# Delta-rule attention in 64-token chunks, two batches packed into one 128-row unit, four correction sweeps instead of six

## The edit

A unit now holds 64 tokens of two batches: rows 0 to 63 are batch hf-group 0 (batches 0, 1) and rows 64 to 127 the other (batches 2, 3). L is block diagonal with two 64-row blocks (the mask `upper` has its off-diagonal block set to zero). The number of jobs stays 12, but all of them are consecutive chunks of the same 32 sequences, so each job reads the state that the one before it wrote. REFINE falls from 6 to 4, and the steps of the dropped sweeps leave the lists; nothing else in the lists moves. The matmuls that touch the state become more and narrower. `u` gets one column block for each of the two batches, zero outside its own rows. Layout lambdas, loads and stores follow.

```diff
@@ sizes @@
-    NC = S // C
-    N = B * H
+    W = 64
+    AB = C // W
+    JOBS = S // W
+    NC = JOBS // 2
+    HG = B // AB
+    U = HG * H
+    N = 2 * U
...
-    REFINE = C // LB + 2
+    REFINE = W // LB + 2
...
-        u = sb("a_u", [C, N, DP], F32)
+        u = sb("a_u", [C, U, AB, DP], F32)
...
@@ load_k, load_v and load_q likewise @@
-                for b in range(HG * hf, HG * hf + HG):
-                    sp.dma_start(k_raw[:, gs(b), :], k[b, :, bass.ds(c * C, C), :].rearrange("h p d -> p h d")
-                                 ).then_inc(sh[hf]["k_in"], 16)
+                for ab in range(AB):
+                    sp.dma_start(k_raw[rows(ab), hs(hf), :], k[batches(ab), :, bass.ds(token(hf, c), W), :]
+                                 .rearrange("b h t d -> t (b h) d")).then_inc(sh[hf]["k_in"], 16)
@@ store_y @@
-                    for r in range(2):
-                        sp.dma_start(xT.rearrange("(h p d) t -> h d p t", d=D, h=2)[r, :, :, bass.ds(c * C + g * S, C)],
-                                     y_T[DP * r:DP * r + D, :, g, :]).then_inc(sh[hf][f"y_stored{i}"], 16)
+                    for ab in range(AB):
+                        for r in range(2):
+                            sp.dma_start(xT.rearrange("(p r d) t -> r d p t", d=D, r=2)
+                                         [r, :, :, bass.ds((HG * ab + i) * S + token(hf, c), W)],
+                                         y_T[DP * r:DP * r + D, :, g, rows(ab)]).then_inc(sh[hf][f"y_stored{i}"], 16)
@@ gpsimd, start @@
-            for padded in (q_raw, kn, kx, u):
+            for padded in (q_raw, kn, kx):
                 nc.gpsimd.memset(padded[:, :, D:DP], 0.0).then_inc(s["made"], 1)
-            gp.wait_ge(s["made"], 13)
+            nc.gpsimd.memset(u[:, :, :, :], 0.0).then_inc(s["made"], 1)
+            nc.gpsimd.memset(upper[0:W, W:C], 0.0).then_inc(s["made"], 1)
+            gp.wait_ge(s["made"], 14)
@@ scalar, update_out @@
-                    nc.scalar.activation(u[:, gs(HG * hf + i), 0:D], heads(d_bank(i)[:, 0:H * D], D), ACT.Copy
-                                         ).then_inc(sg["d_out"][i], 1)
+                    for ab in range(AB):
...
@@ vector @@
-            dve.wait_ge(s["made"], 9)
+            dve.wait_ge(s["made"], 14)
...
-                    got = heads(d_bank(i)[:, 0:HP * DP], DP)
+                    got = d_bank(i)[:, :].rearrange("c (p a d) -> c p a d", a=AB, d=DP)
                     for r in range(2):
                         at = slice(DP * r, DP * r + DP)
-                        own = slice(DP * r, DP * r + D)
-                        last = nc.vector.tensor_tensor(state[at, gp2(g), own], state[at, gp2(g), own],
-                                                       got[at, :, 0:D], ALU.add)
+                        own = state[at, i * HP:(i + 1) * HP, :, DP * r:DP * r + D]
+                        last = nc.vector.tensor_tensor(own, own, got[at, :, :, 0:D], ALU.add)
@@ tensor, state_read @@
-                    pe.wait_ge(sg["state"][i], count("state", job, 1, 2))
+                    pe.wait_ge(sg["state"][i], count("state", job, 1, 1))
...
-                        last = nc.tensor.matmul(sum_bank(i)[:, p, :, :].rearrange("c r d -> c (r d)"),
-                                                kbqT[:, g * HP + p, 0, :], state[:, g * HP + p, :], start=p == 0, stop=True,
-                                                skip_group_check=True)
+                        for ab in range(AB):
+                            last = nc.tensor.matmul(sum_bank(i)[rows(ab), 2 * p:2 * p + 2, 0:D], kbqT[:, g * HP + p, 0, rows(ab)],
+                                                    heads(state[:, i * HP + p, ab, :], DP)[:, :, 0:D], start=p == 0, stop=True,
+                                                    skip_group_check=True)
@@ tensor, old_output @@
-                        nc.tensor.matmul(y_bank(i)[:, p, :], state[:, g * HP + p, :], kbqT[:, g * HP + p, 1, :],
-                                         start=p == 0, stop=False, skip_group_check=True)
+                        for ab in range(AB):
+                            for r in range(2):
+                                at = slice(DP * r, DP * r + DP)
+                                nc.tensor.matmul(y_bank(i)[at, p, rows(ab)], state[:, i * HP + p, ab, at],
+                                                 kbqT[:, g * HP + p, 1, rows(ab)], start=p == 0 and ab == 0, stop=False,
+                                                 skip_group_check=True)
@@ tensor, state_change @@
-                            last = nc.tensor.matmul(d_bank(i)[DP * r:DP * r + DP, p * DP:p * DP + D], kn[:, g * H + 2 * p + r, :],
-                                                    u[:, g * H + HP * r + p, 0:D], start=True, stop=True)
+                            change = heads(d_bank(i)[DP * r:DP * r + DP, p * AB * DP:(p + 1) * AB * DP], DP)
+                            last = nc.tensor.matmul(change[:, :, 0:D], kn[:, g * H + 2 * p + r, :], u[:, i * H + 2 * p + r, :, 0:D],
+                                                    start=True, stop=True)
@@ tensor, new_output @@
-                            h = g * H + HP * r + p
-                            last = nc.tensor.matmul(y_bank(i)[DP * r:DP * r + DP, p, :], u[:, h, :], p_T[:, h, :],
-                                                    start=False, stop=True, skip_group_check=True)
+                            for ab in range(AB):
+                                last = nc.tensor.matmul(y_bank(i)[DP * r:DP * r + DP, p, rows(ab)], u[:, i * H + 2 * p + r, ab, :],
+                                                        p_T[:, g * H + 2 * p + r, rows(ab)], start=False, stop=True,
+                                                        skip_group_check=True)
@@ tensor, the first half of a phase, without its dropped steps @@
                 small_step(prep, 0, 0)
                 correction(solve, 1, 0)
                 small_step(prep, 0, 1)
-                correction(solve, 0, 2)
                 gather(solve, 1, 0)
                 small_step(prep, 1, 0)
-                gather(solve, 0, 2)
                 off_transposes(prep, 0)
                 small_step(prep, 0, 2)
                 small_step(prep, 1, 1)
                 correction(solve, 1, 1)
-                correction(solve, 0, 3)
+                correction(solve, 0, 2)
                 small_step(prep, 0, 3)
                 small_step(prep, 1, 2)
                 gather(solve, 1, 1)
                 small_step(prep, 0, 4)
                 small_step(prep, 1, 3)
-                gather(solve, 0, 3)
-                correction(solve, 1, 2)
                 small_step(prep, 1, 4)
                 small_step(prep, 0, 5)
                 off_transposes(prep, 1)
-                correction(solve, 0, 4)
-                gather(solve, 1, 2)
                 small_step(prep, 0, 6)
                 small_step(prep, 1, 5)
-                gather(solve, 0, 4)
+                gather(solve, 0, 2)
                 sum_of_deltas(solve, 0)
...
```

More of the change, by code:

```diff
@@ L78, in delta_rule_attention @@
         t_large_x = l_small
-        state = sb("a_state", [C, N // 2, C], F32)
-        y_T = sb("a_y_T", [C, HP, B, C], F32)
+        state = sb("a_state", [C, U // 2, AB, C], F32)
+        y_T = sb("a_y_T", [C, HP, 2 * HG, C], F32)
         prep_bank = [ctx.enter_context(nc.psum_tensor(f"a_prep{n}", [C, 512], F32)) for n in range(4)]
@@ L91, in delta_rule_attention @@
                         d_out=REFINE, kv_mm=1, state=1, y_mm=1, y_out=1)
-        jobs_before = dict(norm_step=1, vb=2, kb=2, trans_mm=1, l_lo=1, off_out=1, large_out=1, rb=2, kv_mm=2, state=2, y_out=1)
+        jobs_before = dict(norm_step=1, vb=2, kb=2, trans_mm=1, l_lo=1, off_out=1, large_out=1, rb=2, kv_mm=2, state=1, y_out=1)
         s = {n: sem("a_" + n) for n in once}
@@ L108, in delta_rule_attention @@
         hs = lambda hf: slice(hf * HG * H, (hf + 1) * HG * H)
[L109 to L113, removed]
+        us = lambda i: slice(i * H, (i + 1) * H)
+        rows = lambda ab: slice(W * ab, W * (ab + 1))
+        per_unit = lambda m, g: m[:, gs(g)].unsqueeze(2).to_broadcast([C, H, D])
+        two = lambda m: m.rearrange("c (p r) n -> c r p n", r=2)
         heads = lambda m, n: m.rearrange("p (h n) -> p h n", n=n)
@@ L138, in load_v @@
             def load_v(hf, c):
-                for b in range(HG * hf, HG * hf + HG):
-                    sp.dma_start(v_raw[:, gs(b), :], v[b, :, bass.ds(c * C, C), :].rearrange("h p d -> p h d")
-                                 ).then_inc(sh[hf]["v_in"], 16)
+                for ab in range(AB):
+                    sp.dma_start(v_raw[rows(ab), hs(hf), :], v[batches(ab), :, bass.ds(token(hf, c), W), :]
+                                 .rearrange("b h t d -> t (b h) d")).then_inc(sh[hf]["v_in"], 16)
@@ L143, in load_q @@
             def load_q(hf, c):
-                for b in range(HG * hf, HG * hf + HG):
-                    for r in range(2):
[L146 to L150, removed]
```

(44 more changed lines are left out.)

79 lines of the change are left out of this document (36 added, 43 removed).

## The computation

```python
batch, n_heads, seq, head_dim = (4, 8, 768, 48)          # float32
def _attn_ref(q, k, v, beta):
    k_n = k / (np.linalg.norm(k, axis=-1, keepdims=True) + 1e-06)
    state = np.zeros((B, H, D, D), dtype=np.float32)
    for t in range(S):
        kt, vt, bt = (k_n[:, :, t], v[:, :, t], beta[:, :, t, None])
        y[:, :, t] = np.einsum('bhd,bhde->bhe', q[:, :, t], state)
        v_old = np.einsum('bhde,bhd->bhe', state, kt)
        state = state + bt[:, :, :, None] * np.einsum('bhd,bhe->bhde', kt, vt - v_old)
x = _moe2_ref(_moe_ref(attention output as [3072 tokens, 384]))
```

## Where the time went without the edit

| what | value |
|---|---|
| median of three runs (lowest to highest) | 1055.18 us (1055.18 to 1058.17) |
| span of the profiled execution | 1057.6 us |
| TensorE (PE) busy, share of the span | 1002.4 us, 95% |
| VectorE (DVE), ScalarE (ACT), GpSimd (POOL) busy | 575.1, 494.1, 332.4 us |
| last evacuation of the attention begins | 383.43 us |
| identity-weight matmuls of the small steps (L728), 60 to 300 us | 117, 14 to a phase: 28.7 us a phase |
| first squares of the keys on POOL begin | 6.02 us, right behind the fillings of q_raw, kn, kx and u |
| granted PE clock, 25 to 60 us, and 60 to 380 us | 0.76, 1.00 |

### One profiled run, no edit

The page is one execution under the profiler, slowest core; times in us unless marked ns, Lnnn a source line. Parts: engine busy times, 40 slices in busy tenths (PEclk is TensorE's granted clock), DMA queues, the critical chain, the costliest instruction groups (busy, mean ns, idle before and its releaser), DMA issues.

```text
span 1057.6 us, 26808 instructions
## 1 busy us (share of the span) xinstructions
PE 1002.4 (95%) x10997; PEld 867.3 (82%) x10997; DVE 575.1 (54%) x1067; ACT 494.1 (47%) x1007; POOL 332.4 (31%) x300
## 2 busy tenths in 40 slices
PE   3799999999999849999999999999999999999997
PEld 3699998999999737887878878878786988898986
DVE  3576777777677627544343443433456355554555
ACT  2566666666666425433343333433335343343333
POOL 4655665556655400020020100200204612231223
PEclk9699999999999988999999999999999999999999
DMA  6323332333320026010010100100117055225532
GB/s 148 67 60 83 73 65 63 73 83 83 82 69 18 18 91 215 10 60 1 1 59 0 59 0 0 59 0 0 60 49 250 2 179 178 87 94 179 179 119 90
DMA packets 135818, 79.51 MB, mean 75 GB/s; under 512 B 78840, under 2 KB 126464, under 8 KB 135712
## 3 DMA queue, kind: packets, MB, share of 16 engines
q1 hardware_dynamic: 133312, 73.27, 24.4%
q10 hardware_dynamic: 2400, 4.72, 1.2%
HBM read 63.03 MB, written 14.94 MB: 74 GB/s over the span
## 4 chain that ended last, share of the span: by engine, by line
PE 57%; DVE 2%; ACT 2%; issue 1%; DMA 1%; DVEq 0%; ACTq 0%; SPq 0%
PE m_out L1544 29%; PE m_hid L1544 27%; ACT m_x_f L1243 1%; DVE m_act_r L1442 1%; PE m_out L1564 1%; DMA m_raw<-in_moe_w_in_dram 1%; DVE m_ex_lo L1458 1%; PE m_out L1574 0%; DVE m_g_lo L1445 0%; ACT m_g_hi L1226 0%; ACT m_act_r L1223 0%; DVE m_early_weights L1463 0%; ACT m_early_weights L1262 0%; ACTq L1245 0%; ACT m_early_weights L1259 0%
## 5 line engine op out<-in xcount | busy, mean ns | idle before, releaser
L1442 DVE SCALAR_TENSOR_TENSOR m_act_r<-m_act_r,m_sb_col 128x512 f32<-128x512 f32 x96 | 81.0, 844 | 137.5 <-ACT m_act_r L1223 137.3
L1172 POOL TENSOR_TENSOR m_early_weights<-m_raw,m_early_weights 128x384 fp32r<-128x384 f32 x64 | 71.0, 1113 | 220.7 <-ACT m_early_weights L1259 220.2
L1158 POOL TENSOR_TENSOR m_sq<-m_x_f 128x512 f32<-128x512 f32 x18 | 20.1, 1132 | 324.7 <-ACT m_x_f L1243 323.9
L1223 ACT ACTIVATE m_act_r<-m_hid 128x512 f32<-128x512 f32 x96 | 57.1, 595 | 135.3 <-PE m_hid L1544 135.3
L1226 ACT ACTIVATE m_g_hi<-m_act_r,m_sb_col 128x512 fp32r<-128x512 f32 x96 | 69.6, 725 | 101.8 <-DVE m_act_r L1442 101.8
L1544 PE MATMUL m_out<-m_early_weights,m_g_hi 128*128 128x384 f32 x448 | 115.5, 339 | 0.0
L1445 DVE SCALAR_TENSOR_TENSOR m_g_lo<-m_act_r,m_sb_col,m_g_hi 128x512 fp32r<-128x512 f32 x96 | 72.2, 752 | 76.1 <-ACT m_g_hi L1226 76.1
L1544 PE MATMUL m_hid<-m_x_hi,m_early_weights 128*128 128x512 f32 x288 | 97.8, 401 | 15.2 <-DVE m_x_lo L1331 15.2
L1544 PE MATMUL m_hid<-m_ex_hi,m_early_weights 128*128 128x512 f32 x336 | 111.2, 392 | 0.9 <-DVE m_ex_lo L1458 0.9
L583 DVE TENSOR_TENSOR a_resid_b<-a_vb,a_solve 128x384 bf16<-128x384 f32 x144 | 78.2, 552 | 54.4 <-PE a_solve L810 31.9
L1544 PE MATMUL m_out<-m_g_hi,m_early_weights 128*128 128x512 f32 x288 | 97.1, 391 | 1.1 <-DVE m_g_lo L1445 1.1
(11 more groups left out here) (212 smaller groups left out, 2392.8 us busy)
## 6 DMA issues: line engine op xcount, KB each, us to landing
m_raw<-in_moe_w_dram SPq DMA_DIRECT2D x64, 384.0 KB, 7.0
a_b_rows<-in_beta_dram SPq DMA_DIRECT2D x48, 128.0 KB, 3.2
m_x_raw<-x2T_scratch SPq DMA_DIRECT2D x8, 768.0 KB, 4.6
out_dram<-m_acc SPq DMA_DIRECT2D x7, 768.0 KB, 3.6
a_k_raw<-in_k_dram SPq DMA_DIRECT2D x24, 192.0 KB, 3.3
a_q_raw<-in_q_dram SPq DMA_DIRECT2D x48, 96.0 KB, 2.8
a_v_raw<-in_v_dram SPq DMA_DIRECT2D x24, 192.0 KB, 4.0
xT_scratch<-a_y_T SPq DMA_DIRECT2D x48, 96.0 KB, 2.1
```

The costliest lines, as they stand in the source:

```text
L1158: nc.gpsimd.tensor_tensor(sq[:, min(k, 1), :], x2_f[:, k, :], x2_f[:, k, :], ALU.mult).then_inc(s["x2_sq"], 1)
L1172: nc.gpsimd.tensor_tensor(w1_part(1, f), w1_raw[:, :, c], f32(w1_part(0, f)), ALU.subtract).then_inc(e["w1_lo_ready"], 1)
L1223: nc.scalar.activation(act_r[:, f % RING, :], hid[f % RING][:, :], ACT.Relu).then_inc(s["relu_ready"], 1)
L1442: nc.vector.scalar_tensor_tensor(out=rr, in0=rr, scalar=sb_col[:, 0:1], in1=rr, op0=ALU.mult, op1=ALU.mult).then_inc(s["sq_ready"], 1)
```

## Measured

Change in run time: -0.19%.

The changed kernel took 1055.43 us (median of 12 runs) beside 1057.64 us for the kernel before on the same chips: ratio 0.9981, interval 0.9972 to 0.9990. That is 2.2 us, where about 18 were forecast. One run of each kernel that took over 2000 us is left out of the ratio.

What follows compares the result with a forecast made beforehand. TensorE was taken to bound the attention. From 1055.2 us, minus 16 (net 1.4 a phase over 11 full phases), minus 4.4 (last phase), plus 1.7 (start), gave 1036.5; predicted 1037 us, range 1025 to 1050.

Steps and rivals of the forecast that it cites:

- What bounds the kernel before: In the attention TensorE bounds the kernel: busy 39.81 of 40 us, while VectorE has 28.45 and ScalarE 26.95.
- I allow 0.5 us a phase: In each full phase, new waits where dropped sweeps were filler between small steps, and two update_out activations: 0.5 us.
- The sweeps' own worth: Two sweeps of two groups dropped per full phase remove 4 x 0.75 = 3.0 us of TensorE matmuls.
- The price of the removed matmuls: In a dropped sweep, a 16-matmul gather takes 0.40 us, a correction of 8 half that, each identity matmul about 0.15.
- The packing's cost: Narrower float32 matmuls that touch the state add 0.55 us a group, 1.1 us a phase.
- The last phase: The last attention phase has no filler; a round takes 2.18 us, so two fewer save 4.4 us.
- The start: At the kernel's start, filling all of u delays the first squares: loses about 1.7 us.
- The new dependence: Each job's dependence on the job just before costs nothing: state added before next state_read, two microseconds of key products between.

## Afterwards

### Why the prediction was wrong

**The time.** Forecast were 1037 us (1025 to 1050); measured were 1055.43 us against 1057.64, 2.2 us less. The direction was right; of about 18 us of gain 2.2 appeared, and the time lies 18 us above the forecast.

**What bounds the kernel before.** Right. TensorE was busy for 39.81 of 40 us, and 48 extra matmuls a phase, 1.2 us, lengthened a phase of the kernel before by 0.92 us and the program by 11.3 us.

**The step that failed: "I allow 0.5 us a phase" for new waits.** The forecast took a phase as TensorE's work plus a small allowance, and no row stands behind its size. The dropped sweeps stood between steps that wait for each other by way of ScalarE and VectorE, and covered those round trips; the packing lengthened the round trip through `update_out`. Matmuls fell by 2.54 us a phase, and the phase fell from 28.57 to 28.37: 2.3 us of it came back as waits. That is the main cause of the outcome. Putting 48 matmuls a phase, on constants, back at three of the waiting places showed half of it: these 1.2 us lengthened a phase of the changed kernel by 0.06 us and one of the kernel before by 0.92, so 1.1 us were idle at these three places alone; the rest follows from the difference of matmul work and phase. Each half of the change alone shows where the waits came from: with the sweeps dropped alone 1.6 us of the 3.0 came back, with new waits ahead of a gather that waits for `delta_out` and among the small steps; with the packing alone a phase grew by 1.31 us for 0.46 us of matmuls, and the new wait is the one for `update_out`. Over 11 phases the 1.8 us beyond the allowance make about 20 us.

**The sweeps' own worth.** In the forecast, with waits and last phase, 3.0 x 11 - 5.5 + 4.4 = 32 us. Dropping them alone, in 128-token chunks, gave 19.3 us (1039.32 us beside 1058.57); a phase fell by 1.43 us of the 3.0 removed. The price of the removed matmuls was right: a gather starts a matmul every 25 ns (0.40 us for 16), and so did the 48 matmuls on constants. The Trainium skill, "TensorE: Matmul & The Clock Gate", section "Wait — 56ns, not 53.3ns?", gives about 25 ns as the least from start to start for small matmuls; the trace agrees.

**The packing's cost.** Forecast were 1.1 us of matmuls a phase and 1.7 at the start, 14 us; packing alone cost 18.7 us (1077.24 us beside 1058.57), 1.31 a phase. Its matmul work was over-priced: 0.46 us a phase. The forecast read the length of each row (0.97 us for `state_read`, 0.86 for `new_output`) where the starts are 0.89 and 1.03 us apart, and estimated 38 and 46 ns a record for 64 and 96 columns where 34 to 36 and 39 were measured. The rest is waiting: 0.5 us for the second activation of `update_out`, since with a single one a phase fell from 28.37 to 27.86; and the 0.26 us that `state_read` saved went nowhere, as the stretch from the one of group 1 to `old_output` took 11.07 us with the packing alone and 11.08 before. The remainder of about 0.1 us is not named. On the narrow matmuls: over 128 columns, 16 float32 records with 64-column weights (`new_output` before) took 1.03 us, 64 ns each, where 8 with 128-column weights took 0.89, 111 ns each. The Trainium skill, "TensorE: Matmul & The Clock Gate", section "Why this matters for your kernels", has small matmuls run concurrently when their outputs are put at partitions of different column groups; the trace fits that, as these write rows 0 to 63 and 64 to 127 in turn, but no run here takes the turns away.

**The last phase.** Forecast was a gain of 2 x 2.18 = 4.4 us. From the first `delta_out` of that phase to its last evacuation it was 20.56 us before and 19.97 after, a gain of 0.6. ScalarE's timeline of the changed kernel there:

```profile
365.35 0.49 ACT L395 ACTIVATE a_delta<-a_solve 128x384 bf16<-128x384 f32 x1 [1.42 <-PE a_solve L790]
367.53 0.96 ACT L395 ACTIVATE a_delta<-a_solve 128x384 bf16<-128x384 f32 x2 [1.69 <-PE a_solve L790]
370.65 0.49 ACT L395 ACTIVATE a_delta<-a_solve 128x384 bf16<-128x384 f32 x1 [2.17 <-PE a_solve L790]
372.69 0.98 ACT L403 ACTIVATE a_u<-a_solve 64x384 f32<-64x384 f32 x2 [1.55 <-PE a_solve L790]
375.63 0.60 ACT L411 ACTIVATE a_y_T<-a_solve 128x512 f32<-128x512 f32 x1 [1.95 <-PE a_solve L853]
```

Before, both groups' deltas came out together in each round, 2.18 us apart. Now only one pair does (367.53, x2), and the next delta comes 3.12 us later. In the lists that were kept, group 0's third correction stands behind group 1's second, so the round from 365.35 to 367.53 us serves group 1 alone; that this order is the reason is read from the lists and was not run by itself. The 3.12 us have a further reason: TensorE lost its clock there. The granted clock is the third number from the end of a row; first the changed kernel, then the kernel before.

```profile
368.00:369.00 1.00, 0.93 (x28) 0.93 (x29) 0.32 (x1) 0.48 (x2) 0.00 (x0) 0.80 0.00 0
369.00:370.00 1.00, 1.00 (x12) 0.57 (x9) 0.79 (x2) 0.00 (x0) 0.00 (x0) 0.50 0.09 16
370.00:371.00 1.00, 1.00 (x17) 0.84 (x17) 0.00 (x0) 0.35 (x1) 0.00 (x0) 0.50 0.00 0
371.00:372.00 1.00, 1.00 (x26) 1.00 (x24) 0.00 (x0) 0.14 (x1) 0.00 (x0) 0.50 0.00 0
```

```profile
370.00:372.00 2.00, 1.61 (x48) 1.29 (x44) 0.84 (x3) 0.96 (x2) 0.00 (x0) 1.00 0.00 0
```

`sum_of_deltas`, one correction and `old_output` took 3.1 us there (369.16 to 372.28); at the full clock they take about 0.4, 0.2 and 1.1 us in the same trace. I estimate from this that the clock cost 1.4 us, and that without its fall the last phase would have gained about 2 us. The forecast had no term for the clock. With the sweeps dropped alone the phase took 18.49 us, 2.1 less than before, with a clock of 0.50 from 354 to 357 us; with the packing alone it kept the full clock and took 22.15, 1.6 more, of which the two activations of 0.49 us, twice on the chain, are 1.

**The start.** Forecast was +1.7 us; the first `state_read` begins at 46.63 us instead of 44.37, so +2.3. Filling `u` took 1.80 us instead of 0.53, and the casts and transposes on the other engines now wait for it: VectorE's first cast began at 7.34 us instead of 4.31. The forecast had only the squares of the keys wait.

**The clock elsewhere.** In the phases that repeat, TensorE had its full clock before and after, so the clock does not explain 28.37 us. In the first of the 11 phases of the profiled changed kernel it fell to 0.50 from 62 to 64 us, and that phase took 29.49 us; the same phase before took 28.69 at the full clock.

**The new dependence.** Right: no `state_read` waited for the state of the job before; it was added 2.5 us ahead of the read.

**The sum.** The forecast was 1055.2 - 16 - 4.4 + 1.7 = 1036.5 us, where its 16 is 1.4 x 11, which is 15.4. Added to that, 20 for waits, -7 for matmuls priced too high, 3.8 for the last phase and 0.6 for the start give 1054; the kernel before took 2.5 us more in the median of its twelve runs than the 1055.2 that the forecast started from, which gives 1056.5 beside the measured 1055.43. The last of the 11 phases, for which no following job is prepared, makes up for about this 1 us: from `state_read` to `state_read` it fell by 1.4 us (26.06 to 24.64) and not by 0.2.

### What to carry to other kernels

Where one engine is full and its instruction list interleaves several chains that go through other engines, work that is removed is worth its time only until the chains' round trips show. Before pricing a removal, take each wait-for-evacuation step next to it and add up what is left between it and the step that it waits for: where that falls below the round trip through the evacuation, nothing more is gained. Here one small step started 0.71 us after the one before it with nothing between them (174.40 to 175.11 us in the changed kernel), of which 0.2 us were its own matmuls. And a change that joins a gain with a cost is to be measured in halves: here -19 and +19 us hid behind -2.

### What the runs showed of the hardware that was not expected

The clock can fall behind a wait of less than a microsecond. The changed kernel was also run with the same steps in another order, which gathered the short waits of a phase into one of 0.82 us. TensorE was busy for 0.31 of the microsecond 208 to 209 there and then ran at half its clock, 1.2 of 2.4 GHz, for over three microseconds:

```profile
core 0: us, PE busy (x) PEld busy (x) DVE busy (x) ACT busy (x) POOL busy (x), PEclk, DMA share, GB/s
...
208.00:209.00 1.00, 0.31 (x9) 0.22 (x9) 0.87 (x2) 1.00 (x3) 0.44 (x1) 1.00 0.06 16
209.00:210.00 1.00, 0.95 (x23) 0.93 (x25) 0.93 (x4) 0.95 (x4) 0.00 (x0) 0.78 0.00 0
210.00:211.00 1.00, 1.00 (x22) 0.98 (x20) 0.22 (x1) 0.75 (x1) 0.70 (x1) 0.50 0.00 0
211.00:212.00 1.00, 1.00 (x28) 0.80 (x24) 0.42 (x1) 0.25 (x1) 1.00 (x3) 0.50 0.00 0
212.00:213.00 1.00, 1.00 (x20) 0.99 (x20) 0.34 (x1) 0.69 (x3) 1.00 (x1) 0.51 0.00 0
213.00:214.00 1.00, 1.00 (x23) 0.96 (x21) 0.51 (x2) 0.93 (x3) 1.00 (x2) 1.00 0.57 114
```

The granted clock is the column PEclk. The stretch from `old_output` to `state_change` took 4.80 us in such a phase and 3.83 in the next one, which had the same 0.82 us wait and kept the full clock. The two kinds alternated through the whole run, so the order lost 0.97 us in every second phase to this, five times: about 5 of the 5.8 us by which it (1061.21 us) was slower than the changed kernel (1055.43). The Trainium skill, "TensorE: Matmul & The Clock Gate", section "What's actually happening", has the gate set by how busy the engine was shortly before; that agrees with the fall behind the mostly idle microsecond. Why the same wait left the clock alone in every other phase, these runs don't show. In the last phase, too, where the rounds leave gaps, the clock fell in the changed kernel and with the sweeps dropped alone, and in the kernel before and with the packing alone it did not.

An activation of 64 rows took as long as one of 128: the two of `update_out` over 384 columns took 0.98 us, and the single one over all 128 rows 0.49.
